# Retention, MoE and dense MLP: the token table summed in PSUM, the pass table inside pass 0, the dense end by banks

## The edit

The table of token numbers is no longer in memory. For each tile GpSimd makes two operands from the places, and TensorE adds their product to `ids_ps`, half a bank of `st_ps`; VectorE copies the sums to `pick0` (pass 0, after nine tiles) and to `id_table` (all), and later passes copy their numbers from there. Only the first decay table is loaded, and GpSimd multiplies it for the other five. A tile from the second on is one load. The constants come in two loads. Expert units are loaded at other points of the tile loop; the first weight splits of VectorE come behind the tiles. The pass table is worked out between the steps of pass 0, which now stands ahead of the loop over the other passes. `transpose_rows` signals each half (`half_done`). The first two dense up steps stand in each width's branch. In the last four dense steps the down products go bank by bank.

```diff
-                for i, done in ((0, qk_in), (1, kv_in)):
-                    sp.dma_start(tile_in[:, t % LOADS, 2 * i:2 * i + 2, :].rearrange("p s n -> p (s n)"),
-                                 qkv[t, :, 2 * DM * i:2 * DM * (i + 1)]).then_inc(done[t % LOADS], 16)
-                if t < CHUNKS:
-                    sp.dma_start(decay_of(t), decay[t, :, :]).then_inc(decay_in[t], 16)
+                if t == 0:
+                    sp.dma_start(tile_in[:, 0, 0:2, :].rearrange("p s n -> p (s n)"), qkv[0, :, 0:2 * DM]
+                                 ).then_inc(qk0_in, 16)
+                    sp.dma_start(tile_in[:, 0, 2:4, :].rearrange("p s n -> p (s n)"), qkv[0, :, 2 * DM:4 * DM]
+                                 ).then_inc(tile_done[0], 16)
+                else:
+                    sp.dma_start(tile_in[:, t % LOADS, :, :].rearrange("p s n -> p (s n)"), qkv[t, :, :]
+                                 ).then_inc(tile_done[t % LOADS], 16)
...
-                if t in (5, 7, 9):
-                    u = (5, 7, 9).index(t)
-                    load_unit(u, experts[0, u, :, :])
-            for u in range(3, UNITS):
-                load_unit(u, experts[0, u, :, :])
+                if t in (4, 6):
+                    load_unit(t // 2 - 2, experts[0, t // 2 - 2, :, :])
             for t in range(TILES - 6, LATE):
                 store_rows(t)
-
-            sp.wait_ge(filed, 16 * LATE)
-            load_picks(0)
-            for t in range(LATE, TILES):
+            load_unit(2, experts[0, 2, :, :])
+            for t in range(LATE, TILES - 1):
                 store_rows(t)
-            sp.wait_ge(filed, 16 * TILES)
+            sp.wait_ge(rows_in[1], 16)
+            load_unit(3, experts[0, 3, :, :])
+            store_rows(TILES - 1)
             sp.wait_ge(table_done, 1)
             n_pass = sp.value_load(passes[0:1, 0:1], min_val=EXPERTS, max_val=PASSES - 1)
             n_more = sp.value_load(passes[0:1, 1:2], min_val=EXPERTS - 1, max_val=PASSES - 2)
...
-                row = sp.value_load(table[0:1, bass.ds(p, 1), 1], min_val=0, max_val=EXPERTS * TOKENS - WIDE)
-                sp.wait_ge(rowsT_done, p0 + 1)
-                sp.sem_inc(picks_turn, 1)
-                load_picks(row)
...
+            def decay_table(c0):
+                if c0 == 1:
+                    pool.wait_ge(decay_in, 16)
+                step = ct[:, C_STEP + c0 * DC:C_STEP + (c0 + 1) * DC]
+                nc.gpsimd.tensor_tensor(decay_of(c0).rearrange("p (c n) -> p c n", c=DC),
+                                        decay_of(0).rearrange("p (c n) -> p c n", c=DC),
+                                        step.unsqueeze(2).to_broadcast([PART, DC, PART]), ALU.mult
+                                        ).then_inc(decay_done, 1)
+
+            def mark_places(t):
+
+                pool.wait_ge(routed, t + 1)
                 if t == 0:
-                    pool.wait_ge(no_ids_out, 16)
-                pool.wait_ge(routed, t + 1)
-                pool.indirect_dma_start(expert_ids, bass.IndirectOffsetOnAxis(ap=row_at[:, t:t + 1], axis=0),
-                                        token_u[:, t:t + 1], None).then_inc(filed, 16)
+                    pool.wait_ge(consts_in, 16)
+                    pool.wait_ge(columns_in, 16)
+                if t >= 2:
+                    pool.wait_ge(ids_done, t - 1)
+                at = pos[:, t:t + 1]
+                link(nc.gpsimd.tensor_scalar(part_of[:], at, -(PART - 1) / 2, 1 / PART, ALU.add, ALU.mult))
+                link(nc.gpsimd.tensor_scalar(rounded[:], part_of[:], ROUND, None, ALU.add))
+                nc.gpsimd.tensor_scalar(below[:], rounded[:], -ROUND, -float(PART), ALU.add, ALU.mult)
+                link(nc.gpsimd.tensor_scalar(whole[:], ct[:, C_PLACE:C_PLACE + TILES], rounded[:, 0:1], None,
+                                             ALU.is_equal))
+                pair = ct[:, C_PAIR + 2 * t:C_PAIR + 2 * t + 2]
+                link(nc.gpsimd.tensor_tensor(token_at[:], whole[:].unsqueeze(2).to_broadcast([PART, TILES, 2]),
+                                             pair.unsqueeze(1).to_broadcast([PART, TILES, 2]), ALU.mult))
+                nc.gpsimd.tensor_scalar(low_mark[:, t % 2, :], columns_sb[:, 0:PART], below[:, 0:1], at,
+                                        ALU.subtract, ALU.is_equal).then_inc(marked, 1)
+                shape = [PART, EXPERTS, 2 * TILES]
+                nc.gpsimd.tensor_tensor(by_expert[:, t % 2, :, :], onehot[:, t, :].unsqueeze(2).to_broadcast(shape),
+                                        token_at[:].rearrange("p a n -> p (a n)").unsqueeze(1).to_broadcast(shape),
+                                        ALU.mult).then_inc(marked, 1)
...
-            pool.wait_ge(picks_in, 16)
-            gather_rows(token_rows[0:PART * LATE, :], last_early)
+            pool.wait_ge(pick0_done, 1)
+            gather_rows(token_rows[0:PART * LATE, :], pick0, last_early)
             for t in range(LATE, TILES):
-                file_tokens(t)
+                mark_places(t)
             for i in range(4):
                 pool.wait_ge(rows_out[i], 16 * len(range(i, TILES, 4)))
-            pool.wait_ge(table_done, 1)
+            pool.wait_ge(class_done, 1)
             n_pass = pool.value_load(passes[0:1, 0:1], min_val=EXPERTS, max_val=PASSES - 1)
-            pool.sem_inc(mid_done, 2)
+            pool.sem_inc(mid_done, 2 + 2 * LATER)
             with pool.Fori(0, n_pass) as p:
-                pool.wait_ge(picks_in, 16 * p + 32)
-                pool.wait_ge(rowsT_done, p + 1)
+                pool.wait_ge(table_done, 1)
+                at = pool.value_load(table[0:1, bass.ds(p + 1, 1), 1], min_val=0, max_val=PLACES)
+                pool.wait_ge(id_table_done, 1)
+                pool.wait_ge(half_done, 2 * p + 2)
+                nc.gpsimd.tensor_copy(pick[:], id_table[:, bass.ds(at, WIDE // PART)]).then_inc(pick_copied, 1)
+                pool.wait_ge(pick_copied, p + 1)
                 pool.sem_inc(gather_turn, 1)
-                gather_rows(token_rows, last_row)
+                gather_rows(token_rows, pick, last_row)
...
-                if j == 0:
-                    pool.wait_ge(out_free, 64 * b + 16)
-                    nc.gpsimd.tensor_copy(block_ids[:], ids[:, BLOCK // PART * b:BLOCK // PART * (b + 1)]
-                                          ).then_inc(block_ids_done, 1)
-                    pool.wait_ge(block_ids_done, b + 1)
-                pool.wait_ge(out_done, 4 * b + j + 5)
-                pool.indirect_dma_start(out, bass.IndirectOffsetOnAxis(ap=block_ids[:, j:j + 1], axis=0),
+                pool.wait_ge(out_done, 4 * b + j + 1)
+                at = BLOCK // PART * b + j
+                pool.indirect_dma_start(out, bass.IndirectOffsetOnAxis(ap=ids[:, at:at + 1], axis=0),
...
-            act.dma_start(ct[:], consts).then_inc(consts_in, 16)
+            act.dma_start(ct[:, 0:C_BEFORE], consts[:, 0:C_BEFORE]).then_inc(masks_in, 16)
+            act.dma_start(ct[:, C_BEFORE:], consts[:, C_BEFORE:]).then_inc(consts_in, 16)
+            act.dma_start(decay_of(0), decay).then_inc(decay_in, 16)
...
+            def id_sums(n, out, sums):
+
+                parts = ids_ps.rearrange("p (a n) -> p a n", n=2)[:, 0:n, :]
+                link(nc.vector.tensor_scalar(sums, parts[:, :, 0], float(PART), float(ABSENT), ALU.mult, ALU.add))
+                return nc.vector.tensor_tensor(out, parts[:, :, 1], sums, ALU.add)
+
+            def first_picks():
+                dve.wait_ge(ids_done, LATE)
+                id_sums(WIDE // PART, pick0[:], pick_sum[:]).then_inc(pick0_done, 1)
+
+            def fill_ids():
+                dve.wait_ge(ids_done, TILES)
+                id_sums(PLACES, id_table[:, 0:PLACES], id_sum[:]).then_inc(id_table_done, 1)
+
+            def clear_state():
+
+                dve.wait_ge(ids_done, CHUNKS // 2)
+                nc.vector.memset(st_ps.rearrange("p c n -> p (c n)")[:, 0:DM // 2], 0.0).then_inc(state_cleared, 1)
...
-                if t >= TILES - LO_AHEAD:
-                    split_lo(t - TILES + LO_AHEAD, t - TILES + LO_AHEAD + 1)
+                if t == TILES - 1:
+                    first_picks()
                 if t >= 1:
                     choose_expert(t - 1)
             scale_x(TILES - 1)
+            place_rows(TILES - 3)
             read_ranks(TILES - 2)
+            mark_rows(TILES - 3)
             place_rows(TILES - 2)
             choose_expert(TILES - 1)
+            mark_rows(TILES - 2)
             read_ranks(TILES - 1)
             place_rows(TILES - 1)
+            mark_rows(TILES - 1)
...
+            def sum_up():
+
+                nc.vector.reduce_sum(prs[:, 0, ZP:], over[:], AX.X)
+                for i, s in enumerate((1, 2, 4)):
+                    for run in (pre, prs):
+                        last = nc.vector.tensor_tensor(run[:, i + 1, ZP:], run[:, i, ZP:],
+                                                       run[:, i, ZP - s:ZP + EXPERTS - s], ALU.add)
```

(225 more changed lines are left out.)

151 lines of the change are left out of this document (77 added, 74 removed).

## What the kernel has to compute

```python
# attention: B 2, H 8, S 768, D 64
for t in range(S):
    state = gamma[None, :, None, None] * state + np.einsum('bhd,bhe->bhde', k[:, :, t], v[:, :, t])
    y[:, :, t] = scale * np.einsum('bhd,bhde->bhe', q[:, :, t], state)
# MoE: N 1536 tokens, D 512, E 8, F 1024, capacity 384; expert = argmax of the logits
for i in range(N):
    e = expert_idx[i]
    if counts[e] < capacity:
        disp[e, counts[e]] = x[i]; pos[i] = counts[e]; counts[e] += 1; keep[i] = True
h = np.maximum(np.einsum('ecd,edf->ecf', disp, w1), 0.0)
y = np.einsum('ecf,efd->ecd', h, w2)
out[i] = gate_w[i] * y[expert_idx[i], pos[i]]      # kept tokens, 0 for the rest
# dense: D 512, F 2048
h = x @ w_in
g = h * (1.0 / (1.0 + np.exp(-h)))
return g @ w_out
```

## Where the time went without the edit

| what | value |
|---|---|
| median of 3 executions | 546.56 us (545.24 to 546.64) |
| profiled execution, its own time | 544.14 us |
| its span in the trace | 542.0 us |
| PE busy | 509.1 us, 94% |
| DVE busy | 306.2 us, 56% |
| ACT busy | 239.9 us, 44% |
| POOL busy | 101.3 us, 19% |
| PE share of the chain that ended last | 88% |
| w_lo split on DVE (L671) | 112 times, mean 1282 ns |

### One profiled run, no edit

One profiled execution on the slowest core, in us unless ns is written; L12 is line 12 of the kernel. 1 busy time (PEld: TensorE's weight loads), 2 busy tenths in 40 slices (PEclk: granted clock), 3 DMA queues, 4 the chain that ended last, 5 costly groups with the idle time before them and its releaser, 6 DMA issues.

```text
span 542.0 us, 9236 instructions
## 1 busy us (share of the span) xinstructions
PE 509.1 (94%) x3340; PEld 444.6 (82%) x3340; DVE 306.2 (56%) x586; ACT 239.9 (44%) x431; POOL 101.3 (19%) x95
## 2 busy tenths in 40 slices
PE   4978887999999999999899999999999999999993
PEld 3857666999999999999778888888888888888882
DVE  2785866686877767867563534454343535444320
ACT  1323522665675665666643434353333435343220
POOL 3314332140430412403381000021000003000002
PEclk9997987999999999999999999999999999999997
DMA  8999941947638557476385232234322235200002
GB/s 299 306 213 350 274 174 36 341 136 281 205 134 299 190 185 261 162 259 231 113 143 91 79 119 114 77 117 128 145 77 77 79 119 192 78 1 0 1 0 77
DMA packets 20796, 83.51 MB, mean 154 GB/s; under 512 B 6334, under 2 KB 6590, under 8 KB 13600
## 3 DMA queue, kind: packets, MB, share of 16 engines
q1 hardware_dynamic: 16560, 76.04, 43.0%
q0 software_dynamic: 3248, 6.69, 3.3%
q10 hardware_dynamic: 960, 0.39, 0.3%
HBM read 78.00 MB, written 6.35 MB: 156 GB/s over the span
## 4 chain that ended last, share of the span: by engine, by line
PE 88%; DVE 4%; DMA 3%; issue 3%; POOL 1%; POOLq 0%; ACT 0%; DVEq 0%
PE up_ps L960 14%; PE up_ps L962 14%; PE up_ps L961 14%; PE acc_ps L967 10%; PE acc_ps L961 8%; PE acc_ps L960 8%; PE acc_ps L962 8%; PE acc_ps L968 5%; DMA tile_in<-qkv 2%; PE sc_ps L824 2%; PE y_ps L861 1%; PE tp_ps L954 1%; DMA ct<-consts 1%; PE y_ps L838 1%; PE st_ps L853 1%
## 5 line engine op out<-in xcount | busy, mean ns | idle before, releaser
L671 DVE TENSOR_TENSOR w_lo<-stage,w_hi 128x1024 fp32r<-128x1024 f32 x112 | 142.9, 1282 | 0.1
L504 ACT CAST w_hi<-stage 128x1024 fp32r<-128x1024 f32 x112 | 115.8, 1041 | 0.0
L803 DVE TENSOR_TENSOR act_out<-up_ps,act_out 128x512 f32<-128x512 f32 x48 | 33.2, 692 | 143.5 <-ACT act_out L576 143.5
L576 ACT ACTIVATE act_out<-up_ps 128x512 f32<-128x512 f32 x48 | 28.7, 598 | 159.7 <-PE up_ps L962 159.7
L967 PE MATMUL acc_ps<-h_two,w_hi 128*128 128x432 f32 x256 | 82.5, 374 | 0.0
L960 PE MATMUL up_ps<-mid_hi,w_lo 128*128 128x512 f32 x192 | 75.8, 395 | 2.3 <-issue 1.9
L962 PE MATMUL up_ps<-mid_hi,w_hi 128*128 128x512 f32 x192 | 75.7, 394 | 0.0
L961 PE MATMUL up_ps<-mid_lo,w_hi 128*128 128x512 f32 x192 | 75.7, 394 | 0.0
L961 PE MATMUL acc_ps<-w_lo,h_two 128*128 128x512 f32 x192 | 75.3, 392 | 0.0
L960 PE MATMUL acc_ps<-w_hi,h_two 128*128 128x512 f32 x192 | 74.9, 390 | 0.0
L960 PE MATMUL up_ps<-x_two,w_lo 128*128 128x216 f32 x256 | 72.0, 281 | 2.9 <-DVE x_two L748 2.9
(11 more groups left out here) (126 smaller groups left out, 706.7 us busy)
## 6 DMA issues: line engine op xcount, KB each, us to landing
stage<-experts SPq DMA_DIRECT2D x32, 1024.0 KB, 5.7
stage<-dense SPq DMA_DIRECT2D x24, 1024.0 KB, 4.8
tile_in<-qkv SPq DMA_DIRECT2D x24, 512.0 KB, 10.0
token_rows<-x_wt SPq DMA_DIRECT2D x12, 256.0 KB, 11.5
out_sb<-decay SPq DMA_DIRECT2D x4, 256.0 KB, 7.9
act_out<-decay SPq DMA_DIRECT2D x2, 256.0 KB, 7.1
rows<-token_rows,pick POOLq DMA_INDIRECT x18, 5.8
ct<-consts ACTq DMA_DIRECT2D x1, 240.5 KB, 5.9
```

The lines of the kernel that those rows point to most:

```text
L504: nc.scalar.copy(w_hi[:, ring, :, :], src).then_inc(hi_done, 1)
L576: nc.scalar.activation(act_out[:, g % 2, :], up_ps[:, g % 2, :], ACT.Sigmoid).then_inc(sig_done, 1)
L671: nc.vector.tensor_tensor(w_lo[:, ring, :, :], src, w_hi[:, ring, :, :].bitcast(F32), ALU.subtract).then_inc(lo_done, 1)
L803: nc.vector.tensor_tensor(act_out[:, g % 2, :], up_ps[:, g % 2, :], act_out[:, g % 2, :], ALU.mult).then_inc(silu_done, 1)
```

## Measured

The edit saved 1.2% of the run time.

The changed kernel takes 539.65 us (538.98 to 540.99, 4 executions) against 546.6 us (545.24 to 547.16, 4 executions) before: ratio 0.988, interval 0.9853 to 0.9906. The forecast was 533 us with a range of 527 to 540 us, so the time lies at the upper end of the range and the kernel gained about half of what was expected. The two profiled executions took 544.14 and 539.93 us, with spans of 542.0 and 538.1 us: of the 6.9 us between the medians these two traces can show 3.9.

A forecast was written before the change was run, and what follows sets the result against it. The prediction took DMA engines to bound the kernel up to the last tile, then VectorE's small operations, then TensorE until 532 us. Savings of 8 + 3.5 + 1.5 + 0.5 = 13.5 us gave 533 us, range 527 to 540.

The forecast's parts named there:

- The front: Up to the last tile's arrival: 2.3 MB less to load at 288 GB/s, taken as 8 us saved.
- the limited stretch: The first five slices, 67 us, up to the last attention tile, where the DMA engines were said to bound the kernel.
- the shorter first loads: At the front, the shorter first loads of constants were to add perhaps 1 us of gain.
- The table's place: Before pass 0: 7.7 us of VectorE's small operations shrink to 3.4 us; with some waiting left, 3.5 us saved.
- the table work inside pass 0: Some 6 us of VectorE work in pass 0: 1 us lost, returned by TensorE standing less at the low clock before it.
- The dense end: At the kernel's end, one queued issue on GpSimd left instead of three, minus a hidden-step wait: 1.5 us saved.
- The copy at 531.57 us: At the end, taken as the first ACT copy; GpSimd's last issue, at 536.12 us, starts 4.5 us behind it.
- The dense entry: At the start of the dense layer: 0 to 1 us saved, counted as 0.5 us in the sum.
- GpSimd as the pace of the tiles: Twelve tiles, 1.5 us more each from seven small linked GpSimd operations; with VectorE's table work stalling pass 0, 550 us.

## Review

### Why the prediction was right in direction and wrong in size

**The main cause.** The forecast was 533 us and the kernel took 539.65. The faster front was lost inside pass 0, because all that pass 1 needs from memory waits for the pass table, and the change put the table behind the start of pass 0. The first up product came 7.8 us earlier (89.1 to 81.3 us), but the table was ready at 93.0 us instead of 86.4, and SyncE issued the first weights of pass 1 at 95.4 us (94.8 before): 14.1 us into pass 0 instead of 5.7. ScalarE then stood 7.8 us for a unit (1 MB of an expert's weights), TensorE 6.0 us for the gathered rows, and TensorE's granted clock fell to 0.66 in the stretch 100 to 110 us. With the table worked out ahead of pass 0 again, and all the rest of the change kept, the kernel took 530.9 us, ratio 0.9808 (0.9738 to 0.9877) to the kernel before on that chip. The unedited change had 0.9979 (0.9947 to 1.001) on another chip: the intervals are apart.

**The front, predicted at 8 us by less data in the limited stretch: near, at 6.2 us.** That is by how much the last tile's scores started earlier. The share of the DMA engines in the fifth slice fell from nine tenths to six, and from the second tile's scores (13.27 us) to the last one's (61.35 us) TensorE needed 4.8 us a tile. No run put the five decay loads back, so that the gain comes from the smaller data is argued. The 1 us that the shorter first loads were to add did not appear: the second tile waited for its 1 MB load until 13.2 us, and its scores had started at 12.60 us before.

**The table's place, predicted to save 3.5 us before pass 0: saved 0.7 us.** The prediction took the 7.7 us of VectorE's small operations as time in which TensorE waited. The trace of before shows TensorE at work on the rows until 86.2 us, with one wait of 1.3 us for gathered rows, and waiting for VectorE for 2.9 us only. After the change its last products for the rows ended at 78.2 us, and 3.1 us went by to the first up product: 1.1 us of waiting for GpSimd's operand for the last tile, one product, and 1.72 us at "issue". VectorE meanwhile did two weight splits (2.33 us) and waited 1.1 us for ScalarE's copy of the rows. From the last of the class sums (the counts from which the width is chosen) to the first up product it took 7.7 us before and 7.0 and 6.7 us in two profiles after, and 7.8 us with the table put ahead of pass 0 again. So hiding the table there was worth about 1 us.

**The step that failed outright: for the table work inside pass 0 the prediction said "I expect 1 us lost", returned by less time at the low clock.** It asked only whether VectorE had room for the work, not who waits for the result. The table work did not hurt VectorE's own stream: with the work left in pass 0 but the unit loads, the gather and ScalarE freed from waiting for it, the kernel took 531.0 us. The time from the first up product to the last transposes of rows was 168.6 us before, 177.0, 175.5 and 176.0 in three profiles with the table's waits in pass 0, 167.0 with those three waits away and 169.6 with the table ahead. So 8.4 us were lost against the kernel before: 7.0 us as standing of TensorE between its first up product and 120 us (none before), and the rest, an estimate from the granted clocks (0.87 and 0.90 as means of these stretches), at the low level. The low clock at the start of pass 0 did become shorter, as was expected (0.83 in 80 to 90 us, against 0.74 in 90 to 100 us before), but a second spell came behind the standing (0.66 in 100 to 110 us), and the two together were longer than the one before. The run with the three waits away had neither spell, so of its lead of 10 us some 1.7 us may come from the first one (an estimate: a granted clock of 0.83 over 10 us is 3.4 us at the lower of the two levels, 1.2 in place of 2.4 GHz), which also was absent in one run whose pass 0 was not edited.

**One wait hid the other.** With only the unit loads of pass 1 freed from the table the kernel took 537.1 us (ratio 0.9922), with only the gather freed 536.6 us (0.9916), and neither interval is apart from that of the unedited change. With both freed and ScalarE's read of the table moved to the end of the pass, it took 531.0 us (0.9826). What ScalarE's read was worth alone was not measured. The Trainium skill, page "DMA: Bandwidth & Descriptors", section "Anatomy of one DMA — SWDGE (gpsimd) path", says that DMA engines do not wait on semaphores: the wait is on the issuing sequencer, before dispatch. The trace agrees: SyncE stood 19.0 us at its wait for the table, issued nothing from 74.1 to 95.4 us, and the DMA engines moved 0 GB/s from 80 to 90 us.

**The dense end, predicted at 1.5 us: right.** The last scatter's issue came 1.0 us behind TensorE instead of 3.2, against 0.7 us that TensorE waited for the last hidden step, the activations that the last down products need. (The copy at 531.57 us, from which the prediction counts, was ScalarE's second; its first began at 530.94. The 1.5 us do not hang on it.)

**The dense entry, predicted at 0 to 1 us, was worth 2.1:** the dense layer's first product came 6.3 us behind the last transposes instead of 8.4. With the dense entry and the dense end undone the kernel took 541.5 us, 2.05 us more than the unedited change and ratio 1.0011 (0.9978 to 1.0045) to the kernel before on the same chip: without them the whole change, faster front and all, is worth nothing that can be measured.

**GpSimd as the pace of the tiles,** in the prediction the strongest way to the slower side (550 us), did not happen. GpSimd's busy time rose from 101.3 to 132.0 us, and TensorE still needed 4.8 us a tile. TensorE waited for GpSimd for 1.8 us in all up to 92 us (4.1 before), 1.1 of them behind the last tile.

**What stays open.** The kernel before took 546.6 us where the change was first timed and 540.5 and 541.5 us on the two chips of the experiments, with executions from 538 to 546 us; the kernel after stayed at 539.4 to 539.7. So the gain was 1.2% in one place and 0.2% (not clear of none) in another, and the account by traces above holds for one execution of the kernel before, of 544.14 us. No trace of a quick execution of the kernel before was taken. That its front, full of transfers, varies with the chip fits, but is only argued.

### What to carry to other kernels

Before a chain of small operations is moved from the critical path into a busy stage, list everything that waits for its result, the issuing queues above all: here the next stage's loads and gather hung on it, and a stage that starts sooner also wants them sooner. Take the price of such a chain from the wait list of the engine that is to gain, not from the chain's length: here 7.7 us of small operations held TensorE for 2.9. Compute such a table ahead when it costs a microsecond there, or let the first iteration do without it. And when a resource has two waits on the same late event, take both away before judging either.

### What the runs showed that was not expected

- TensorE spent 1.72 us at "issue" between the last row split (79.55 us) and its first up product. In the program its value loads and the choice of a width stand there; that they fill this time is argued. A like gap of 1.88 us stood before the dense layer and is gone where two up steps follow the loop inside the branch; with them outside again the wait list has 1.9 us of issue at that place.
- From the table's last write to the first unit issued SyncE took 2.4 us (93.0 to 95.4 us); three value loads stand between in the program.
- Indirect transfers of 256 KB, issued one behind the other on GpSimd, come 1.27 us apart, so four of them queue for 3.8 us.
- In all five profiles in which TensorE stood inside pass 0 for what hung on the table (four times the gathered rows, once only a hidden step behind a unit's weights), its granted clock in 100 to 110 us was 0.66 to 0.75. In the three without such a wait it was 1.00 there. Such a wait inside a full stage cost its own length and then some time at the low clock.
